# Retention and routed experts on one core: decay factors split between mask, state and finished rows, with routing groups 3-3-3-2-1

**Profile.** The page is one execution under the profiler, slowest core; times in us unless marked ns, Lnnn a source line. Parts: engine busy times, 40 slices in busy tenths (PEclk is TensorE's granted clock), DMA queues, the critical chain, the costliest instruction groups (busy, mean ns, idle before and its releaser), DMA issues.

```text
span 273.9 us, 5270 instructions
## 1 busy us (share of the span) xinstructions
PE 252.9 (92%) x2119; PEld 218.8 (80%) x2119; DVE 177.7 (65%) x356; ACT 116.7 (43%) x179; POOL 69.6 (25%) x65
## 2 busy tenths in 40 slices
PE   8699988998797799999999999999999999999980
PEld 4588777887694698798799889889878988987960
DVE  0433878998868468557756846758763785684750
ACT  1022435444436364447426616444742562552720
POOL 0454148473257400150140122013012001001101
PEclk9799999999999999999999999999999999999997
DMA  7999999954993477673792683668378087362100
GB/s 224 389 346 351 317 413 374 356 176 143 365 378 115 136 304 268 228 276 113 271 345 64 280 283 149 252 231 277 123 276 323 19 306 271 142 227 117 30 2 25
DMA packets 13401, 63.57 MB, mean 232 GB/s; under 512 B 2671, under 2 KB 2799, under 8 KB 11328
## 3 DMA queue, kind: packets, MB, share of 16 engines
q1 hardware_dynamic: 10096, 56.28, 57.0%
q0 software_dynamic: 3280, 6.94, 6.9%
HBM read 56.27 MB, written 11.10 MB: 246 GB/s over the span
## 4 chain that ended last, share of the span: by engine, by line
PE 73%; DVE 8%; issue 7%; DMA 5%; ACT 3%; SPq 1%; POOL 1%; POOLq 0%; ACTq 0%
PE ps L1194 20%; PE ps L1197 10%; PE ps L1170 9%; PE ps L1171 9%; PE ps L1172 9%; DMA q_and_k_by_dim<-qkv 5%; PE ps L1039 3%; DVE w_split L814 3%; PE ps L1029 3%; PE ps L1127 2%; PE ps L1160 2%; PE ps L1079 2%; ACT w_split L572 1%; PE ps L1053 1%; PE ps L1066 1%
## 5 line engine op out<-in xcount | busy, mean ns | idle before, releaser
L814 DVE TENSOR_TENSOR w_split<-w_raw,w_split 128x1024 fp32r<-128x1024 f32 x72 | 87.1, 1225 | 12.7 <-ACT w_split L588 8.3
L1194 PE MATMUL ps<-w_split,hT_parts 128*128 128x512 f32 (+1 forms) x256 | 83.9, 399 | 2.1 <-ACT hT_parts L616 2.0
L588 ACT CAST w_split<-w_raw 128x1024 fp32r<-128x1024 f32 x64 | 65.0, 1047 | 0.5 <-DMA w_raw<-w 0.5
L1170 PE MATMUL ps<-xT_parts,w_split 128*128 128x240 f32 x224 | 61.7, 276 | 1.7 <-issue 1.7
L1171 PE MATMUL ps<-xT_parts,w_split 128*128 128x240 f32 x224 | 61.3, 274 | 0.0
L1172 PE MATMUL ps<-xT_parts,w_split 128*128 128x240 f32 x224 | 61.3, 274 | 0.0
L1194 PEld LDWEIGHTS ps<-w_split,hT_parts 128*128 128x128 f32 (+1 forms) x256 | 46.5, 182 | 16.1 <-ACT hT_parts L616 4.0
L509 POOL DMA_INDIRECT out<-y_rows,scatter_idx x16 | 17.7, 1105 | 150.0 <-DVE y_rows L857 150.0
L1197 PE MATMUL ps<-w_split,hT_parts 128*128 128x512 f32 (+1 forms) x128 | 50.3, 393 | 0.0
L1170 PEld LDWEIGHTS ps<-xT_parts,w_split 128*128 128x128 f32 x224 | 42.3, 189 | 2.1 <-issue 1.9
L616 ACT ACTIVATE hT_parts<-ps 128x480 fp32r<-128x480 f32 x28 | 16.0, 572 | 62.9 <-PE ps L1172 62.9
(11 more groups left out here) (124 smaller groups left out, 294.6 us busy)
## 6 DMA issues: line engine op xcount, KB each, us to landing
w_raw<-w SPq DMA_DIRECT2D x16, 2048.0 KB, 8.7
q_and_k_by_dim<-qkv SPq DMA_DIRECT2D x12, 512.0 KB, 7.5
k_and_v_by_token<-qkv SPq DMA_DIRECT2D x12, 512.0 KB, 6.4
w_raw<-w SPq DMA_DIRECT2D x8, 512.0 KB, 8.4
x_rows_sorted<-x_sorted SPq DMA_DIRECT2D x9, 257.0 KB, 2.9
x_rows_sorted<-x_sorted SPq DMA_DIRECT2D x7, 224.9 KB
x_sorted<-ident_router SPq DMA_DIRECT2D x2, 257.0 KB, 6.7
c_attn_sb<-c_attn SPq DMA_DIRECT2D x1, 512.0 KB, 5.6
```

The costliest lines, as they stand in the source:

```text
L588: nc.scalar.copy(ws[:, u % 2, 0, half, cols], raw[:, half, cols]).then_inc(w_hi[half], 1)
L814: V.tensor_tensor(ws[:, u % 2, 1, half, cols], raw[:, half, cols], ws[:, u % 2, 0, half, cols].bitcast(fp32), ALU.subtract).then_inc(w_lo[ ...
L1170: MM(to, ws[:, par, 0, 0, cols], xT[:, i, 0, 0:w], start=(i == 0), stop=False)
L1194: last = MM(to, hs, ws[:, par, 0, 1, cols], start=(part == 0 and f == 0), stop=(part == 1 and f == KF - 1))
```

**Old kernel.**

- median of 3 runs: 276.42 us
- the profiled execution: 275.93 us, span in its trace 273.9 us
- TensorE busy: 252.9 us (92%)
- VectorE busy: 177.7 us (65%)
- ScalarE busy: 116.7 us (43%)
- GpSimd busy: 69.6 us (25%)
- moved by DMA: 63.57 MB
- granted TensorE clock, mean: 0.987

**Task.**

```python
gamma = 1.0 - 2.0 ** (-5.0 - np.arange(H))
for t in range(S):
    state = gamma * state + einsum('bhd,bhe->bhde', k[:, :, t], v[:, :, t])
    y[:, :, t] = einsum('bhd,bhde->bhe', q[:, :, t], state) / sqrt(D)
x = y.transpose(0, 2, 1, 3).reshape(B, S, H * D)

logits = x @ w_gate                          # (b, s, 8)
local_gate = sigmoid(x @ w_local)            # (b, s)
for b in range(B):
    prev_e = -1
    for s in range(S):
        fresh_e = argmax(logits[b, s])
        e = fresh_e if s == 0 or local_gate[b, s] < 0.5 else prev_e
        prev_e = e
        p = softmax(logits[b, s])            # sum guarded by 1e-9
        out[b, s] = p[e] * (relu(x[b, s] @ w1[e]) @ w2[e])
```

**Modification.**

- The masks aren't loaded. A causal triangle (128x128) and a factor per head and key position are, and VectorE multiplies them into the two mask tiles once. Constants: 216 columns where there were 1,608, loaded with the router's and the routing constants from ScalarE's queue.
- q isn't decayed any more: GpSimd's multiply and its buffer go, the state product takes q as loaded. The factor of the query position and the scale are applied to the finished rows, by eight ScalarE multiplies of 128x64 per chunk instead of one copy, and to the logit parts by one VectorE multiply per group. The router's parts are kept per head (8 parts of 9 columns; the row product has 146 columns where it had 137).
- Four buffers for q and k (three before); the order in which the loads are issued changes with them. Each weight piece comes one chunk later in it.
- Routing groups (0-2), (3-5), (6-8), (9,10), (11). Parts of the routing move to other places in the loop, and the last weight piece of the first expert is split after the loop.
- In the first expert unit the splits of the next expert's w1 come one hidden pair later, and the pad arithmetic behind them.

```diff
...
 NX = NC * B
-MASK = H * P
 KD = DM // P
...
 PIECES = WHALF // PIECE
-XL = P + NE + 1
+XL = P + 2 * (NE + 1)
 SLOTS = 3
+Q_SLOTS = 4
+PARTS = 6
 CAP = NTOK + P
...
-GROUPS = [(0, 1, 2), (3, 4, 5), (6, 7), (8, 9), (10, 11)]
+GROUPS = [(0, 1, 2), (3, 4, 5), (6, 7, 8), (9, 10), (11,)]
 GROUP_OF = {m: g for g, ms in enumerate(GROUPS) for m in ms}
-SCATTERS = {6: (0, 1), 7: (2,), 9: (3, 4), 10: (5,), 11: (6, 7)}
+SCATTERS = {6: (0, 1), 7: (2,), 9: (3, 4), 10: (5,)}
 GMAX = max(len(ms) for ms in GROUPS)
...
-        lgp = sb("logit_parts", [P, 4, HP, NE + 1])
+        lgp = sb("logit_parts", [P, PARTS, H, NE + 1])
+        lgs = sb("logit_parts_scaled", [P, GMAX, H, NE + 1])
         lg = sb("logits", [P, GMAX, NE + 1])
...
         early_x = ExitStack()
-        x0 = sb("x_rows_early", [P, EARLY_X + 2, XW], where=early_x)
+        x0 = sb("x_rows_early", [P, EARLY_X + 3, XW], where=early_x)
         early_x.close()
         hT = sb("hT_parts", [P, KF, 2, 2 * P], fp32r)
+        y_sb = [None, sb("y_rows1", [P, DM])]
         ov_x = sb("over_tokens", [NR, 1])
...
         h_sum = sb("h_sum", [P, 2, 2, P])
-        y_sb = [sb(f"y_rows{j}", [P, DM]) for j in range(2)]
+        y_sb[0] = sb("y_rows0", [P, DM])
...
         early = ExitStack()
-        io_q = sb("q_and_k_by_dim", [P, SLOTS, 2, HP, P], where=early)
+        io_q = sb("q_and_k_by_dim", [P, Q_SLOTS, 2, HP, P], where=early)
         io_v = sb("k_and_v_by_token", [P, SLOTS, 2, HP, P], where=early)
         sm = sb("scores_masked", [P, 2, 2, HP, P], where=early)
-        qd = sb("q_decayed", [P, 2, HP, P], where=early)
         kd = sb("k_decayed", [P, 2, H, D], where=early)
         ca = sb("c_attn_sb", [P, c_attn.shape[1]], where=early)
+        mask = sb("decay_mask", [P, 2, HP, P], where=early)
         st = sb("state", [P, HP, D], where=early)
         xa = sb("attn_xT", [P, 2, HP, P], where=early)
-        x6 = sb("x_rows_late", [P, NX - 2 - EARLY_X, XW], where=early)
+        x6 = sb("x_rows_late", [P, NX - 3 - EARLY_X, XW], where=early)
         early.close()
...
-        mask = ca[:, 0:MASK].rearrange("p (r n t) -> p r n t", r=2, n=HP)
-        o = MASK
-        q_dec = ca[:, o:o + HP * P].rearrange("p (n t) -> p n t", n=HP)
-        o += HP * P
+        causal = ca[:, 0:P]
+        o = P
+        s_decay = ca[:, o:o + H].rearrange("p (r n) -> p r n", r=2)
+        o += H
+        x_dec = ca[:, o:o + H]
+        o += H
         k_dec = ca[:, o:o + NC * H].rearrange("p (c h) -> p c h", c=NC)
...
         s_dec = ca[:, o:o + NC * HP].rearrange("p (c n) -> p c n", c=NC)
+        assert o + NC * HP == c_attn.shape[1]
         ident = idw[:, 0, 0:P]
...
         def x_row(m):
-            if m >= NX - 2:
-                return x0[:, EARLY_X + m - (NX - 2), :]
+            if m >= NX - 3:
+                return x0[:, EARLY_X + m - (NX - 3), :]
             return x0[:, m, :] if m < EARLY_X else x6[:, m - EARLY_X, :]
...
-            if ms[0] == NX - 2:
-                return x0[:, EARLY_X:EARLY_X + 2, col]
             t, at = (x0, ms[0]) if ms[0] < EARLY_X else (x6, ms[0] - EARLY_X)
+            if ms[0] >= NX - 3:
+                t, at = x0, EARLY_X + ms[0] - (NX - 3)
             return t[:, at:at + len(ms), col]
...
-        mask_in = sem("mask_in")
         dec_in = sem("decays_in")
+        mask_ready = sem("decay_mask_ready")
         idw_in = sem("ident_router_in")
...
         init = sem("route_init")
-        qk_in = [sem(f"qk_in{s}") for s in range(SLOTS)]
+        qk_in = [sem(f"qk_in{s}") for s in range(Q_SLOTS)]
         kv_in = [sem(f"kv_in{s}") for s in range(SLOTS)]
...
         m_ready = sem("masked_ready")
-        q_ready = sem("q_decayed_ready")
         k_ready = sem("k_decayed_ready")
...
             def load_qk(m):
-                sp.dma_start(io_q[:, m % SLOTS, :, :, :].rearrange("p a n t -> p (a n t)"),
-                             qkv[m * P:(m + 1) * P, 0:2 * DM]).then_inc(qk_in[m % SLOTS], 16)
+                sp.dma_start(io_q[:, m % Q_SLOTS, :, :, :].rearrange("p a n t -> p (a n t)"),
+                             qkv[m * P:(m + 1) * P, 0:2 * DM]).then_inc(qk_in[m % Q_SLOTS], 16)
...
             load_qk(0)
-            sp.dma_start(ca[:, 0:MASK], c_attn[:, 0:MASK]).then_inc(mask_in, 16)
             load_kv(0)
-            sp.dma_start(ca[:, MASK:], c_attn[:, MASK:]).then_inc(dec_in, 16)
             load_qk(1)
             load_kv(1)
-            sp.dma_start(idw[:, :, :], ident_router.rearrange("p (n e) -> p n e", n=HP)).then_inc(idw_in, 16)
             load_qk(2)
             load_kv(2)
-            sp.dma_start(cr[:, :], c_route[:, :]).then_inc(cr_in, 16)
+            load_qk(3)
             for m in range(SLOTS, NX):
-                sp.wait_ge(sc_done, m - SLOTS + 1)
-                if later(m - SLOTS) > later(m - SLOTS - 1):
-                    sp.wait_ge(q_ready, later(m - SLOTS))
-                load_qk(m)
+                sp.wait_ge(y_done, m - SLOTS + 1)
+                load_kv(m)
+                if m + 1 < NX:
+                    load_qk(m + 1)
                 i = m - SLOTS
...
                     load_piece(i // PIECES, i % PIECES)
-
-                sp.wait_ge(y_done, m - SLOTS + 1)
-                load_kv(m)
-                if m == 5:
+                if m == 4:
                     fill_places()
...
-            def q_decayed(m):
-
-                if m % NC == 0:
-                    return
-                pool.wait_ge(qk_in[m % SLOTS], 16 * (m // SLOTS + 1))
-                if m >= 2:
-                    pool.wait_ge(y_done, m - 1)
-                nc.gpsimd.tensor_tensor(qd[:, m % 2, :, :], io_q[:, m % SLOTS, 0, :, :], q_dec,
-                                        ALU.mult).then_inc(q_ready, 1)
-
             def k_decayed(m):
...
                 if m + 1 < NX:
-                    q_decayed(m + 1)
                     k_decayed(m + 1)
...
                     scatter_rows(SCATTERS[m])
-            scatter_rows((8, 9))
-            scatter_rows((10, 11))
+            for g in range(2, len(GROUPS)):
+                scatter_rows(GROUPS[g])
...
                 act.wait_ge(xl_done, m + 1)
-                if m >= 4:
-                    act.wait_ge(less_ready, GROUP_OF[m - 4] + 1)
-                nc.scalar.copy(lgp[:, m % 4, :, :].rearrange("p (a m) e -> p a m e", a=2),
+                if m >= PARTS:
+                    act.wait_ge(less_ready, GROUP_OF[m - PARTS] + 1)
+                nc.scalar.copy(lgp[:, m % PARTS, :, :].rearrange("p (a m r) e -> p a m (r e)", a=2, m=2),
                                xl_ps[:, :, :, P:XL]).then_inc(l_ready, 1)
-                nc.scalar.copy(x_row(m)[:, 0:DM].rearrange("p (a m w) -> p a m w", a=2, m=2),
-                               xl_ps[:, :, :, 0:P]).then_inc(xr_ready, 1)
+                for h in range(H):
+                    n, r = h // 2, h % 2
+                    last = nc.scalar.mul(x_row(m)[:, h * D:(h + 1) * D], xl_ps[:, n // 2, n % 2, r * D:(r + 1) * D],
+                                         x_dec[:, h:h + 1])
+                last.then_inc(xr_ready, 1)
...
+            act.dma_start(ca[:, :], c_attn[:, :]).then_inc(dec_in, 16)
+            act.dma_start(idw[:, :, :], ident_router.rearrange("p (n e) -> p n e", n=HP)).then_inc(idw_in, 16)
+            act.dma_start(cr[:, :], c_route[:, :]).then_inc(cr_in, 16)
+            act.wait_ge(dec_in, 16)
             for m in range(NX):
...
                     rows_out(m - 1)
-                if m >= 4:
+                if 4 <= m < NX - 1:
                     first_hi((m - 4) // PIECES, (m - 4) % PIECES)
                 for g, ms in enumerate(GROUPS):
-                    if ms[-1] + 2 == m:
+                    if ms[-1] + 2 == m and g < 3:
                         exps(g)
...
+            exps(3)
+            keep_row(3)
             x_hi(0, 0)
...
             keep_row(4)
-            for i in range(PAIRS):
+            first_hi(1, PIECES - 1)
+            low_parts(0, 0)
+            relu(0, 0)
+            for i in range(1, PAIRS):
+                split_hi(1, 0, i - 1)
                 low_parts(0, i)
-                split_hi(1, 0, i)
                 relu(0, i)
+            split_hi(1, 0, PIECES - 1)
             for j, _ in unit_tiles(1):
...
             V.memset(one[:, :], 1.0)
-            dve.wait_ge(mask_in, 16)
+            dve.wait_ge(dec_in, 16)
+            for r in range(2):
+                V.tensor_tensor(mask[:, r, :, :], causal.unsqueeze(1).to_broadcast([P, HP, P]),
+                                s_decay[:, r, :].unsqueeze(2).to_broadcast([P, HP, P]), ALU.mult).then_inc(mask_ready, 1)
+            dve.wait_ge(mask_ready, 2)
...
                 V.tensor_copy(x0[:, 0:EARLY_X, DM + 1].bitcast(i32), token_f[:, 0:EARLY_X])
-                V.tensor_copy(x0[:, EARLY_X:, DM + 1].bitcast(i32), token_f[:, NX - 2:NX]).then_inc(tok_ready, 1)
-                V.tensor_copy(x6[:, :, DM + 1].bitcast(i32), token_f[:, EARLY_X:NX - 2]).then_inc(tok_ready, 1)
```

(88 more changed lines are left out.)

**Outcome.** New time over old: 1.0257, so slower.

The changed kernel takes 282.99 us (median of 4 runs, 282.50 to 284.27); the kernel before, timed beside it, 275.86 us. The ratio is 1.0257, 95% interval 1.0193 to 1.0321: slower by 7.1 us.

The account below looks back on a forecast made before the run. Transfers were taken to bound the first 12 us, chains between engines from 30 us on. The terms -1.2 - 1.0 + 1.5 + 0.5 - 2.5 + 0.5 - 1.0 = -3.2 us gave 273.2 us, range 268.0 to 278.5 us.

Parts of the forecast that it names:

- ScalarE's loop with TensorE's row product: Per chunk: ScalarE's 0.2 + 1.6 + 1.0 + 0.6 us and TensorE's 1.2 us form one loop of some 4.8 us.
- 1.5 us for twelve chunks: Chunks: loss counted for eight ScalarE multiplies replacing the copy, with VectorE's weight half starting later.
- the delay of VectorE's half: Chunks: VectorE's weight half starts later because of the ScalarE multiplies; named within the 1.5 us lost.
- my way to the other side: Multiplies cost 270 ns each, delay VectorE 0.8 us in eight chunks, late w2 load eats tail's gain: 280 us; slower 0.18.
- GpSimd's q multiplies were off the path: Chunks: GpSimd's q multiplies go, but were held to be off the path; no gain counted.
- The start: First loads and the load landing near 34 us: gains of 1.2 us and about 1 us.
- the second q/k load: Start: constants shrink from 823 to 111 KB and leave the loads' queue; 1.2 us gained.
- the late one: The 7.71 us load landing near 34 us has one weight piece less ahead of it; about 1 us gained.
- The wider row product: Chunks: TensorE's row product gets wider; 0.5 us lost.
- The tail's 2.5 us: Region ends to last hidden sum: pad arithmetic and some split work move behind; about 2.5 us gained.
- the later w2 load: Tail: last weight piece and next w2 load come later, ahead of the next token tile in the queue; 0.5 us back.
- the last group of one chunk: Tail: the smaller last group shortens the last routing chain by about 1.0 us.

**Why the prediction was wrong.**

The forecast was 273.2 us, a gain of 3.2 us. The changed kernel takes 282.99 us against 275.86, a ratio of 1.0257. **The main cause is that the finished rows are scaled by eight ScalarE multiplies where one copy was: with one copy put back, which leaves the rows unscaled, the changed kernel takes 276.81 us, ratio 1.0009 (0.9964 to 1.0055).** The reasons, point by point:

**The length of the multiplies was right, their price was not. This is the step that failed.** I took 200 ns each, 1.6 us a chunk; the trace has eight in 1.75 us (339 ns each, overlapping), the copy 0.59. Since ScalarE's loop with TensorE's row product then came to some 4.8 us (my own terms add up to 4.6), no longer than TensorE's own work per chunk, I priced 1.5 us for twelve chunks. They cost some 7 us. The length of ScalarE's loop was the wrong test: the multiplies stand at the head of a chain through three engines. They come between TensorE's row product and ScalarE's high half of the weight piece (0.94 us), behind which VectorE makes the low half (1.22 us), the state (0.34 us) and, last, the routing, whose results TensorE waits for. I named the delay of VectorE's half and gave it no term; my way to the other side had it, at too small a price.

**What the 7 us are made of.** From the scores of the ninth chunk to those of the twelfth the changed kernel takes 21.30 us and the one with one copy 16.85. Of the 4.45 us between them 1.6 are TensorE's lower clock (below), 0.9 are a low half that was held up beside a k multiply of GpSimd (2.08 us instead of 1.22), and the other 2.0 I lay to the later chain itself. The first two aren't a fixed price: a kernel with the same code up to 80 us, in which only a load behind that was moved, had neither in its trace and began the expert part 2.24 us sooner.

Two more runs bear on the chain. With VectorE's state put ahead of the low half, and no work taken away, the changed kernel takes 278.82 us, ratio 1.010 (1.0039 to 1.0161); in the kernel before the same edit makes 1.0044. So the order seems to be worth something only where ScalarE is late; but in the trace more of what came back was fewer collisions with GpSimd and the full clock than the state's 0.33 us. And eight small copies in place of the one in the kernel before, without anything else of the change, cost a ratio of 1.0124 (1.0037 to 1.0212); there most of the traced loss is one low half of 3.79 us, held until two multiplies of GpSimd were over. So that the small operations cost is shown by runs; how much of it goes by the chain and how much by such collisions isn't settled.

**The clock made it larger.** TensorE idles for 2.3 us (45.9 to 48.1), and then the granted clock is 0.58 and 0.57 in the two next stretches of 2 us, where it was 1.00 before; sixteen value products take 1.71 us in the chain where they take 0.88, and the sixteen score products behind them 1.42 where they take 1.09. With the products of the state's update between them, that is 1.6 us on top of the wait (from the end of the wait to the next row product it takes 4.29 us, and 2.70 in the trace of the kernel in which only the later load was moved). The prediction had no term for the clock. It doesn't follow from the wait's length alone: with one copy TensorE idled for 2.02 us in the same place, with only the later load moved for the same 2.29 us, and the clock stayed at 1.00 both times.

**"GpSimd's q multiplies were off the path" was false.** TensorE hardly waited for their results, but they held VectorE up. With the rows copied unscaled, the second unit's rows loaded first and ScalarE's order in the first unit mended, the kernel took 273.08 us, ratio 0.9898; with an unused GpSimd product of the same size put back into it, 278.06 us, ratio 1.007. A VectorE operation of 24 columns then takes 2.96 us, until GpSimd's scatter issue and two multiplies are over. The Trainium skill has the rule, in "SBUF — State Buffer", section "Who interferes with whom": VectorE operations with both inputs in SBUF contend with GpSimd's reads, and the one that comes second waits until the other has finished. By that rule, the trace agrees, and shows more: VectorE waits through several GpSimd instructions in a row. So the change removed a cost that the forecast counted as zero, and the multiplies more than spent it. Its size depends on what meets what: the unused product cost 5.0 us, while all of the old decays (q multiplies, loaded masks, narrower row product) with the rest of the change and those two orders mended took 275.74 us, ratio 0.9995, 2.7 us more than the unscaled variant. And the change put a new such operation on VectorE, the scale of the logit parts: 1.92 us beside GpSimd's work at 44.5 us, 0.37 elsewhere. It takes 1.93 us with one copy too, so it isn't what made the multiplies dear, but it is a cost that the forecast didn't have.

**The start was right in its sum, in part by luck.** I counted 1.2 us for the second q/k load and 1.0 us for the late one; the scores of the ninth chunk start 1.9 us earlier. The second load gave 0.95 us. At the third chunk's scores the lead was 2.3 us, because the kernel before ran there at a granted clock of 0.65 and 0.50 (10 to 12 and 12 to 14 us, after a wait of 2.48 us) and the changed one at 1.00. A table load of 1.28 us, which moved from ScalarE's idle start to behind the first chunk (11.9 us) and wasn't foreseen, took 0.9 us of that back; made early again it moved the end of the chunks by 0.4 us. The late load had cost TensorE a wait of 0.58 us, not 1.0. The wider row product makes an undisturbed chunk 4.80 us where it was 4.74, 0.7 us in twelve where I had 0.5. The Trainium skill gives the same length for the table load, about 1283 ns ("ScalarE: Activation LUTs", section "What ACT_TABLE_LOAD costs").

**The tail's 2.5 us didn't come, for three reasons.** The down products of the first unit start when its last up product ends (81.6 us before, 85.4 after), so moving the pad arithmetic behind them bought nothing; I had read a stretch of VectorE as TensorE's wait. In the new order ScalarE's split of the next w1 precedes the copy that the pair's sum needs, so a pair takes 2.1 us where it took 1.8; with the copy first (and the rows unscaled) the ratio went from 0.997 to 0.9898. That is some 2 us by the ratios; in the trace 1.5 us of it lie between the first up and the last down product, 0.9 of them in the pairs and 0.6 in a clock that didn't fall there this time. And the last scatter took 9.36 us to land beside the 2 MB load of the next w2, which was issued 0.9 us behind it. For the later w2 load I had allowed 0.5 us; it costs 1.6 us, and with the rows' load ahead of the 2 MB the scatter landed in 3.8 us and the stretch fell from 6.17 to 4.57 us.

**The groups.** The 1.0 us for the last group of one chunk was never measured apart. The up products and the routing between them don't begin sooner after the chunks: from the scores of the twelfth chunk to the first up product it is 12.65 us with one copy, 12.71 before.

No version here that does the full computation beats the kernel before. Best were the changed kernel with four orders changed (the state ahead of the low half, the rows' load first, the table load early, the first unit's copy first; 275.95 us, ratio 1.0004, 0.9981 to 1.0026) and the old decays with the new rest (275.74 us, 0.9995, 0.9965 to 1.0025). The 273.08 us variant leaves out the rows' scale; 1% is what a free scale would be worth with its orders.

**What to carry to other kernels.**

Price work added to an engine by what stands behind it in its queue and who waits for that, not by whether the engine's busy time still fits the period; if the added work can't move, try what doesn't need it ahead of it. "GpSimd isn't on the path" isn't enough to call its work free: look for VectorE operations with an odd long duration beside it, and compare the durations of the same operations in both traces before laying a loss to the engine whose work was changed. When a reorder frees an engine early, check which large transfer that releases, and what small one is then queued behind or beside it.

**What the runs showed of the hardware.**

- A VectorE operation with two SBUF inputs that starts while GpSimd works can wait for a whole row of GpSimd instructions: 0.17 to 0.23 us became 2.74 us beside two multiplies and 2.96 us beside a scatter issue and two multiplies; a low half of 1.22 us became 3.79. Operations of VectorE with one input and a constant are held too: 3 columns took 0.98 us beside a k multiply in the kernel before (0.17 elsewhere). Not every one beside a scatter issue is: the logits' scale took its usual 0.37 us there in the 273.08 us variant.
- Where such operations meet varies between executions of the same code, by some 2 us in the chunks with its effect on the clock.
- A ScalarE multiply of 128x64 by a scale per partition lasts 339 ns, but eight in a row end after 1.75 us, one per 0.20 us.
- After 2.3 us without a product TensorE's granted clock fell to 0.58 and 0.57 of full in the two next 2 us stretches, though it was busy again. After the same 2.29 us in another kernel with the same code up to there it stayed at 1.00.
- An indirect scatter of 128 rows took 3.1 us to land in the median of the three that were issued from 80 us on in the changed kernel; the last of them took 9.36 us beside a 2 MB load issued 0.9 us behind it, and 3.8 us with that load out of the way.
